# GpSimd squares the second expert's relu one slot later, behind the vector engine's final product

### What does this kernel compute?

```python
a2k = sm(agents, k); agent_v = a2k @ v
q2a = sm(q, agents)
x = q2a @ agent_v                       # 12480 x 128
# expert 1: 128 -> 2048 -> 128
h = x @ w_in1
P = a[0] + a[1]*h + a[2]*h*h + a[3]*h*h*h
Q = 1 + abs(b[0])*abs(h) + abs(b[1])*h*h
x1 = (P / (Q + 1e-6)) @ w_out1
# expert 2: 128 -> 2048 -> 128
r = maximum(x1 @ w_in2, 0)
y = (s*(r*r) + b2) @ w_out2
```

### What does the change do?

The square of pair m was made in GpSimd's slot m+12, last of the slot, as soon as its relu was there. It is now made in slot m+13, first of the slot, and up to slot 208 it waits as well until `g_ready` has reached n-1 in slot n, that is, until VectorE has ended the final product of its slot n-1. TensorE's slots and all other waits stay.

```diff
 LAG_HID2 = 12
+LAG_SQ = LAG_HID2 + 1
...
             def slot(at, at2, tile, first, j):
                 p = j % PAIRS
                 next_tile = first // PAIRS + 1 < TILES
+                if runs(first, LAG_SQ):
+                    r = rbuf[:, (j - LAG_SQ) % R_BUFS]
+                    pool.wait_ge(relu_ready, at(1 - LAG_SQ))
+                    if first <= SLOTS:
+                        pool.wait_ge(g_ready, at(-1))
+                    nc.gpsimd.tensor_tensor(r, r, r, ALU.mult).then_inc(sq_ready, 1)
                 if p == Q_SCORE_SLOT + 1 and next_tile:
                     q_divide(tile(0, 2))
...
-                if runs(first, LAG_HID2):
-                    r = rbuf[:, (j - LAG_HID2) % R_BUFS]
-                    pool.wait_ge(relu_ready, at(1 - LAG_HID2))
-                    nc.gpsimd.tensor_tensor(r, r, r, ALU.mult).then_inc(sq_ready, 1)
```

### What did one profiled run look like?

How to read it: one execution, slowest core, us unless ns; L and a number is a source line. 1 busy time by engine, 2 the same in 40 slices (tenths; PEclk the granted TensorE clock), 3 DMA queues, 4 the chain that set the end, 5 groups by cost and what they waited for, 6 DMA issues and landing times.

```text
span 1274.6 us, 14030 instructions
## 1 busy us (share of the span) xinstructions
PE 1235.3 (97%) x4415; PEld 782.3 (61%) x4415; DVE 1147.0 (90%) x1027; ACT 1085.6 (85%) x1212; POOL 500.4 (39%) x298
## 2 busy tenths in 40 slices
PE   7876899999999999999999999999999999999998
PEld 3754566666666666666666666666666666666665
DVE  1669999999999999999999999999999999999970
ACT  3358988999898899989889998988999898899973
POOL 0001343444344344434434443443544344354445
PEclk9988999999999999999999999999999999999999
DMA  9840000000000000000000000000000000000000
GB/s 241 200 126 8 0 1 16 16 15 0 15 15 0 15 15 15 0 15 15 0 15 15 15 0 15 15 0 15 15 15 0 15 15 0 15 8 8 1 8 15
DMA packets 12243, 30.04 MB, mean 24 GB/s; under 512 B 1537, under 2 KB 8449, under 8 KB 11969
## 3 DMA queue, kind: packets, MB, share of 16 engines
q1 hardware_dynamic: 12224, 29.81, 8.2%
HBM read 23.41 MB, written 6.39 MB: 23 GB/s over the span
## 4 chain that ended last, share of the span: by engine, by line
PE 91%; DVE 4%; DMA 3%; issue 1%; ACT 0%; SPq 0%; DVEq 0%; ACTq 0%
PE acc L430 26%; PE acc L382 25%; PE hid L403 7%; PE hid L405 7%; PE hid L404 7%; PE hid L370 7%; PE hid L371 7%; PE hid L277 2%; DMA work<-kT 2%; DVE work L657 1%; DVE work L643 1%; DVE work L631 1%; PE acc L326 1%; PE hid L284 1%; DMA work<-v 1%
## 5 line engine op out<-in xcount | busy, mean ns | idle before, releaser
L705 POOL TENSOR_TENSOR work<-work 128x960 f32<-128x960 f32 x208 | 390.7, 1882 | 499.2 <-ACT work L518 499.2
L382 PE MATMUL acc<-work,wout_sb 128*128 128x480 f32 x832 | 373.4, 570 | 14.1 <-DVE work L657 14.1
L430 PE MATMUL acc<-work,wout_sb 128*128 128x480 f32 x832 | 368.4, 565 | 1.0 <-DVE bias L652 1.0
L643 DVE SCALAR_TENSOR_TENSOR work<-work,coef_den 128x960 f32<-128x960 f32 x208 | 329.9, 1586 | 0.0
L657 DVE SCALAR_TENSOR_TENSOR work<-work,coef 128x960 f32<-128x960 f32 x208 | 311.9, 1500 | 15.9 <-ACT work L521 15.9
L513 ACT ACTIVATE work<-work,c_den,coef_den 128x960 f32<-128x960 f32 x208 | 250.5, 1204 | 24.4 <-DVE work L643 21.4
L518 ACT ACTIVATE work<-hid 128x960 f32<-128x960 f32 x208 | 204.1, 981 | 71.3 <-PE hid L405 71.3
L636 DVE SCALAR_TENSOR_TENSOR work<-work,coef,hid 128x960 f32<-128x960 f32 x208 | 252.4, 1214 | 6.4
L631 DVE TENSOR_TENSOR work<-work,hid 128x960 f32<-128x960 f32 x208 | 238.2, 1145 | 17.5 <-ACT work L499 17.5
L403 PE MATMUL hid<-x_hi,win_hi 128*128 128x480 f32 x416 | 246.3, 592 | 0.0
L499 ACT ACTIVATE work<-hid,coef 128x960 f32<-128x960 f32 x208 | 244.5, 1175 | 0.0
(11 more groups left out here) (80 smaller groups left out, 680.3 us busy)
## 6 DMA issues: line engine op xcount, KB each, us to landing
work<-v SPq DMA_DIRECT2D x8, 780.0 KB, 9.1
q_sb<-qT SPq DMA_DIRECT2D x26, 240.0 KB, 2.6
outT<-y_out SPq DMA_DIRECT2D x26, 240.0 KB, 2.0
work<-kT SPq DMA_DIRECT2D x12, 480.0 KB, 7.3
w_in_sb<-w_in SPq DMA_DIRECT2D x2, 1024.0 KB, 16.2
work<-kT SPq DMA_DIRECT2D x2, 240.0 KB, 3.1
ag_two<-agT SPq DMA_DIRECT2D x2, 24.5 KB, 2.5
wout_sb<-w_out SPq DMA_DIRECT2D x2, 0.5 KB, 10.7
```

Of the source, the lines that this page charges most:

```text
L382: mm = nc.tensor.matmul(acc1[:, 0:TILE], wout1_sb[:, 2 * po + c, :], ubuf[:, (j - LAG_OUT1) % U_BUFS, c, :], start=(po == 0 and c == 0), s ...
L430: mm = nc.tensor.matmul(acc2[:, 0:TILE], wout2_sb[:, 2 * po + c, :], rbuf[:, (j - LAG_OUT2) % R_BUFS, c, :], start=(po == 0 and c == 0), s ...
L643: nc.vector.scalar_tensor_tensor(out=q, in0=y, scalar=B_RATIO, in1=y, op0=ALU.add, op1=ALU.mult).then_inc(den1_ready, 1)
L705: nc.gpsimd.tensor_tensor(r, r, r, ALU.mult).then_inc(sq_ready, 1)
```

### How long did it take before?

| what | value |
|---|---|
| median of 3 runs | 1278.13 us (1275.63 to 1281.71) |
| profiled execution, span | 1274.6 us |
| TensorE (PE) busy | 1235.3 us, 97% |
| VectorE (DVE) busy | 1147.0 us, 90% |
| ScalarE (ACT) busy | 1085.6 us, 85% |
| GpSimd (POOL) busy | 500.4 us, 39% |
| L705, the square | x208, mean 1882 ns |
| L631 / L636, read PSUM | x208, mean 1145 / 1214 ns |
| L643 / L657, SBUF alone | x208, mean 1586 / 1500 ns |
| PE idle ahead of L382, ended by DVE L657 | 14.1 us |
| PE idle ahead of L430 | 1.0 us |

### Did it help?

The kernel needs nearly the same time, 0.48% less.

The changed kernel takes 1272.67 us (1268.21 to 1273.11) against 1278.13 us (1275.63 to 1281.71), a ratio of 0.9952 with a 95% interval of 0.9933 to 0.9971, each from seven executions. It is half a per cent faster, where 1277.6 us was forecast and 1273.5 us was the low end of the range. The profiled execution has a span of 1271.1 us.

The account below looks back on a forecast made before the run. The prediction took TensorE to bound the kernel and VectorE's relief to be off its path. Only 0.5 us at the end of the filling came off 1278.13, giving 1277.6 us, range 1273.5 to 1281.5.

Parts of the forecast that it names:

- TensorE bounds the kernel: Between 300 and 1200 us TensorE is busy 898.86 of 900 us; the change removes nothing from it.
- The square stops stretching the two operations on SBUF alone, and does not stretch the two that read PSUM: In each slot on VectorE: L643 from 1.59 and L657 from 1.50 towards 1.2 us, some 0.6 us a slot back.
- The square is still in time: In a steady slot the moved square ends near 715.8 us, some 3.4 us before the second output product needing it.
- The slow side, VectorE becoming the bound: Square stretches both PSUM readers by 1.8 us; 0.05 us a slot over 208 slots, 10 us, gives 1288; slower: chance 0.07.
- That is time off the path, since TensorE waits for nobody there: In the steady slots, VectorE's some 0.6 us a slot was to shorten nothing.
- The 0.5 us at the end of the filling: Between 135 and 155 us TensorE idles 1.43 and 1.04 us; a shorter stretch may give back about 0.5, not more.
- The sum: Whole kernel: 1278.13 us less 0.5 at the end of the filling, 1277.6 us.

### Why the prediction missed

**The main cause.** The kernel became 5.5 us faster, 1278.13 to 1272.67 us (ratio 0.9952, 0.9933 to 0.9971). A tile has eight slots, and once a tile TensorE makes the agent scores of the next tile. Their first weight load must wait for the relu of the slot before. Before the change GpSimd's square overlapped the vector engine's denominator product and held it for 1.95 us where it needs 1.21. ScalarE's Ln waited for that product, and the relu stands behind the Ln. So the relu came 0.26 us late, the weight load began only when the running matmuls had ended, and the scores with the gap ahead of them took 1.06 us of TensorE's chain where they take 0.83 after the change (in every second tile 1.13 and 0.90 us). 23 tiles at 0.23 us make 5.3 us, and what these weight loads waited fell from 18.5 to 13.6 us. The stretch from the first to the last block of second output products fell from 1118.96 to 1113.94 us, by 5.0 us.

This is shown from both sides (each ratio is to executions of the kernel before that ran beside it). With the squares untouched and the scores moved behind the hidden products of expert 1, the kernel took 1272.22 us (ratio 0.9941) and the stretch 1111.8 us. With the change made only for the squares of slots 6 and 7 of each tile, whose overlaps lie on ScalarE's way to that relu, it took 1272.76 us (0.9966) and the stretch 1113.8 us; with the change made only for the other six it took 1277.05 us (0.9988) and the stretch 1119.1 us. With the square one slot later but without its wait for the vector engine the kernel took 1281.52 us (1.0017) and the stretch 1119.0 us.

**TensorE bounds the kernel: right.** It was busy 900.00 of 900 us in the middle of the changed kernel, against 898.86 before.

**The square stops stretching the two operations on SBUF alone, and does not stretch the two that read PSUM: right.** The means went from 1.59 to 1.22 us and from 1.50 to 1.24 us; the PSUM readers stayed at 1.15 and 1.21 us. VectorE got back 1147.0 - 1028.3 = 118.7 us, 0.57 us a slot where 0.6 was forecast. The Trainium skill, "SBUF — State Buffer", section "Who interferes with whom", says that a vector instruction with two SBUF inputs contends with a GpSimd instruction that reads SBUF. The same section of the Trainium skill calls the shared ports an exclusive lock. It is also the Trainium skill's statement there that a vector instruction with at most one SBUF input, outside the two-port modes, does not contend with GpSimd. The traces agree. In the kernel with the change for six squares in eight, one of the other two squares ran from 697.45 to 699.24 us, and a denominator product that started at 697.80 ended at 700.25: 2.45 us instead of 1.21, its end 1.01 us behind the square's. The operations with one input in PSUM kept 1.15 and 1.21 us beside the square.

**The square is still in time: right.** Over the whole run one weight load of the second output product waited for a square, 0.5 us in the drain at the end, and it did so in both kernels. The idle time of its matmuls was 0.7 us, against 1.0 before, and a product of the vector engine ended it.

**The slow side, VectorE becoming the bound: did not happen.** It needed stretched PSUM readers, and they grew by 7 ns at most.

**"That is time off the path, since TensorE waits for nobody there": this step failed.** It put the vector engine's relief at nothing, and the runs show 5.0 us in its place, 0.23 us a tile: a vector operation that ended earlier let the relu, the weight load and so TensorE go ahead earlier. The step was read from 898.86 busy us of 900, and that number hides most of the cost. A weight load that could not be overlapped is no idle time: it lies inside the group of the scores, 1.03 us instead of 0.83. Only the gap ahead of it, 0.03 or 0.10 us, is idle, and the 1.14 us missing from the 900 are these gaps: they add up to 1.16 us in the chain there. The list of waits had the wait for the relu too, but put down to "issue": up to 0.9 us for one weight load where most others show 0.2. After the change it was still up to 0.6 us and cost less, because running matmuls hid most of it. The Trainium skill, "TensorE: Matmul & The Clock Gate", section "Architectural detail: the array is 16× 32×32, not 1× 128×128", says that TensorE's queue can pull a weight load ahead of matmuls in flight. The trace agrees where the relu is there early: in the changed kernel it ended at 696.63 us, and the first load of the scores starts at 696.75, with the matmuls ahead of it running to 696.96. In the kernel before the relu ended at 697.98 and the load started at 698.11, behind the matmuls' end at 698.08, with nothing to hide it.

**The 0.5 us at the end of the filling: left open.** The filling is the part before every engine has work from all stages. The forecast took 0.5 us from it, and no run shows this term. TensorE's idle time ahead of the first output product, ended by the vector engine's final product, fell from 14.1 to 12.2 us; but it was also 12.5 us in the kernel with the later slot and no wait, which relieves nothing. TensorE was busy 8.22 of 10 us between 140 and 150 us before and 8.13 after. From the end of the attention's value products to the steady stretch the kernels took between 74.3 and 79.6 us (77.1 before, 76.6 after), with no order that follows their squares. The runs do not separate half a microsecond there.

**The sum.** It lacked a term of 5.0 us for the steady tiles: 1278.13 less 5.0 is 1273.1 us, and 1272.6 us with the 0.5 us that no run shows; 1272.67 was measured. The range ended at 1273.5 us and had no room for a gain in the steady tiles.

### What carries over to other kernels?

A bottleneck engine that shows 99.9% busy can still be paying for waits: look for a group that takes longer in the chain than the same instructions take elsewhere (here 1.03 us against 0.83 and 0.78), and for a wait called "issue" that is longer than its neighbours'. Such a wait is only a hint, as 0.57 us of it cost next to nothing here. Before calling a relieved engine off the path, follow who waits for it in turn (here the vector engine, ScalarE's Ln, its relu, a weight load of TensorE), and ask of every wait in front of TensorE whether it comes before or after the point at which the next load could start. The cheapest cure may be elsewhere: putting the scores behind work that needs no such wait gained as much as keeping two engines apart.

### What was not expected?

- Fixing the one overlap seen in the trace, with the change made for the square of slot 7 alone, gained nearly nothing (1118.45 us of steady stretch against 1118.96). ScalarE runs without a gap over more than a slot ahead of the critical relu, and the denominator product of slot 6, at 2.72 us, carried the delay in its place. The squares of slots 6 and 7 together gave all of it (1113.83).
- The change for slot 7 alone raised VectorE's busy time, from 1147.0 to 1169.5 us, with one overlap in eight removed. An engine's busy time with such overlaps says how they happen to fall, not how much work there is.
- The steady stretch repeats far better than the whole time: 1118.96, 1119.02 and 1119.12 us in the three kernels with the late relu in every tile, and 1113.94, 1113.92 and 1113.83 us in the three without, while the whole times of the kernel before spread from 1273.45 to 1287.78 us. In the eight profiled executions the stretch began between 145.7 and 151.8 us, and what lay behind its end took 8.0 to 8.1 us in each, so there the rest of the difference comes from ahead of it. Whether the spread of the other executions does too is not shown.
